# Eleven SBUF buffers start 128 bytes lower in a partition

**Trace summary.** One profiled execution on the slowest core, in us unless ns is written; L12 is line 12 of the kernel. 1 busy time (PEld: TensorE's weight loads), 2 busy tenths in 40 slices (PEclk: granted clock), 3 DMA queues, 4 the chain that ended last, 5 costly groups with the idle time before them and its releaser, 6 DMA issues.

```text
span 1186.7 us, 20934 instructions
## 1 busy us (share of the span) xinstructions
PE 1165.6 (98%) x8076; PEld 956.7 (81%) x8076; DVE 926.9 (78%) x1419; ACT 751.6 (63%) x1224; POOL 124.7 (11%) x150
## 2 busy tenths in 40 slices
PE   8999999999999999999999999999999999999998
PEld 8878888777888877788887888888888888888887
DVE  4875676777666677765657898998998988988987
ACT  2565555455555545655546787877877877877865
POOL 2123222011322200133200000000000000000000
PEclk9999999999999999999999999999999999999999
DMA  8412422842241274332209200200200200200000
GB/s 284 155 55 79 142 77 66 277 123 92 80 142 61 76 267 133 109 114 81 80 12 339 84 1 1 72 1 1 71 0 0 71 0 0 71 0 0 36 1 36
DMA packets 40721, 97.60 MB, mean 82 GB/s; under 512 B 4288, under 2 KB 4288, under 8 KB 40640
## 3 DMA queue, kind: packets, MB, share of 16 engines
q1 hardware_dynamic: 40640, 96.49, 24.2%
HBM read 83.89 MB, written 12.58 MB: 81 GB/s over the span
## 4 chain that ended last, share of the span: by engine, by line
PE 57%; DVE 1%; DMA 1%; SPq 0%; issue 0%; ACT 0%; ACTq 0%
PE ps_h L1298 7%; PE ps_h L1293 7%; PE ps_h L1294 7%; PE ps_y L1337 7%; PE ps_y L1333 7%; PE ps_y L1331 7%; PE ps_h L1186 3%; PE ps_h L1193 3%; PE ps_h L1188 3%; PE ps_y L1231 1%; PE ps_y L1236 1%; PE ps_y L1232 1%; DMA oraw<-wo_l 1%; PE ps_y L1222 0%; PE ps_y L1327 0%; PE ps_y L1325 0%
## 5 line engine op out<-in xcount | busy, mean ns | idle before, releaser
L1186 PE MATMUL ps_h<-xop,wop 128*128 128x512 f32 x504 | 197.6, 392 | 5.9 <-DVE x_raw L829 3.3
L1188 PE MATMUL ps_h<-xop,wop 128*128 128x512 f32 x504 | 196.2, 389 | 0.0
L1193 PE MATMUL ps_h<-xop,wop 128*128 128x512 f32 x504 | 156.3, 391 | 0.0
L1293 PE MATMUL ps_h<-x_split,weights 128*128 128x512 f32 x384 | 149.4, 389 | 0.0
L1294 PE MATMUL ps_h<-x_split,weights 128*128 128x512 f32 x384 | 149.4, 389 | 0.0
L1331 PE MATMUL ps_y<-weights,hid 128*128 128x512 f32 x360 | 140.0, 389 | 0.0
L1333 PE MATMUL ps_y<-weights,hid 128*128 128x512 f32 x360 | 140.0, 389 | 0.0
L1186 PEld LDWEIGHTS ps_h<-xop,wop 128*128 128x128 f32 x504 | 94.6, 188 | 29.9 <-DVE x_raw L829 5.1
L829 DVE TENSOR_TENSOR x_raw<-ps_h,probs_t 128x512 f32<-128x512 f32 x72 | 49.4, 686 | 86.3 <-PE ps_h L1193 86.2
L687 ACT ACTIVATE tmp<-ps_h 128x512 f32<-128x512 f32 x96 | 57.2, 596 | 92.4 <-PE ps_h L1298 92.4
L808 DVE TENSOR_TENSOR wop<-rawp,wop 128x448 fp32r<-128x448 f32 x144 | 87.0, 633 | 36.2 <-ACT wop L443 36.2
(11 more groups left out here) (92 smaller groups left out, 2278.3 us busy)
## 6 DMA issues: line engine op xcount, KB each, us to landing
rawp<-wgv_l SPq DMA_DIRECT2D x36, 512.0 KB, 3.6
oraw<-wo_l SPq DMA_DIRECT2D x72, 256.0 KB, 3.8
unit<-k_l SPq DMA_DIRECT2D x24, 512.0 KB, 5.2
unit<-v_l SPq DMA_DIRECT2D x24, 512.0 KB, 4.9
unit<-q_l SPq DMA_DIRECT2D x24, 256.0 KB, 3.5
x_stage<-y_dram SPq DMA_DIRECT2D x6, 1024.0 KB, 5.8
out<-stage SPq DMA_DIRECT2D x24, 256.0 KB, 2.1
braw<-wb_l SPq DMA_DIRECT2D x11, 512.0 KB, 5.7
```

The source lines that it names most:

```text
L1186: nc.tensor.matmul(dst, w_h[k], xop[:, m, 0, k, :], start=first and k == 0, stop=False, skip_group_check=True)
L1188: nc.tensor.matmul(dst, w_l[k], xop[:, m, 0, k, :], start=False, stop=False, skip_group_check=True)
L1193: last = nc.tensor.matmul(dst, w_h[k], xop[:, m, 1, k, :], start=False, stop=k == 1, skip_group_check=True)
L1293: nc.tensor.matmul(dst, lhs(c, 0), x_split[:, 0, c, :], start=(c == 0), stop=False)
```

**Timings so far.**

| what | value |
|---|---|
| median of 3 runs | 1189.63 us (1189.16 to 1196.06) |
| profiled execution, its own time | 1188.67 us |
| its span in the profile | 1186.7 us |
| PE busy | 1165.6 us (98%), 8076 matmuls |
| PEld busy | 956.7 us (81%) |
| DVE busy | 926.9 us (78%), 1419 instructions |
| ACT busy | 751.6 us (63%), 1224 instructions |
| POOL busy | 124.7 us (11%), all of it before 590 us |
| granted clock of TensorE | 1.00 |
| DMA | 97.60 MB, mean 82 GB/s |

**Computes.**

```python
# attention: batch 4, 8 heads, 768 positions, head_dim 64, 8 memory keys
for c in range(S // 32):                     # a chunk of 32 queries sees 16 keys left, 8 right
    k_full = concat([mem_k, k[l_start:r_end]]); v_full = concat([mem_v, v[l_start:r_end]])
    a = softmax(q_c @ k_full.T / sqrt(D))
    out[c] = a @ v_full
x = out as (3072 tokens, 512)
# first feed-forward layer, 512 -> 1536 -> 512
x = (sigmoid(x @ w_gate) * (x @ w_val)) @ w_out
# second feed-forward layer, 512 -> 2048 -> 512
h = x @ w_in
g = (a0 + a1*h + a2*h**2 + a3*h**3) / (1 + |b0|*|h| + |b1|*h**2 + 1e-6)
return g @ w_out2
```

**Change tried.** The 128 bytes between the end of `unit` and the start of `rawp` go, and every buffer from `rawp` on, and `stage`, which lies over `wout`, starts 128 bytes lower. The offsets of all large buffers are then multiples of 2048 (the small tables `ident`, `row_stats` and `coefs` come last). No instruction, transfer, shape or wait differs.

```diff
--- before.py
+++ after.py
@@ -78,18 +78,18 @@
         wop = at("wop", 57344, [P, 2, 2, 1792], F32R)
         hid0 = at("hid0", 86016, [P, 2, 2, 512], F32R)
         unit = at("unit", 94208, [P, 2, HP * P + CT * HP * KEYS + CT * HP * D])
-        rawp = at("rawp", 114816, [P, 2, 2048])
-        probs_all = at("probs", 131200, [P, 2, 512])
-        probs_t_all = at("probs_t", 135296, [P, 2, 512])
-        x_raw = at("x_raw", 139392, [P, 2, KT, 512])
-        hid1 = at("hid1", 155776, [P, TA, 2, 512], F32R)
-        wout = at("wout", 204928, [P, ORING, 2, 512], F32R)
-        oraw = at("oraw", 217216, [P, ORING, 512])
-        stage_a = at("stage_a", 223360, [P, 2, 512])
+        rawp = at("rawp", 114688, [P, 2, 2048])
+        probs_all = at("probs", 131072, [P, 2, 512])
+        probs_t_all = at("probs_t", 135168, [P, 2, 512])
+        x_raw = at("x_raw", 139264, [P, 2, KT, 512])
+        hid1 = at("hid1", 155648, [P, TA, 2, 512], F32R)
+        wout = at("wout", 204800, [P, ORING, 2, 512], F32R)
+        oraw = at("oraw", 217088, [P, ORING, 512])
+        stage_a = at("stage_a", 223232, [P, 2, 512])
         stage_h = at("stage_h", 86016, [P, 2, 512])
-        ident = at("ident", 227456, [P, P])
-        row_stats = at("row_stats", 227968, [P, 2, 8])
-        coefs = at("coefs", 228032, [P, 16])
+        ident = at("ident", 227328, [P, P])
+        row_stats = at("row_stats", 227840, [P, 2, 8])
+        coefs = at("coefs", 227904, [P, 16])


         x_split = at("x_split", 0, [P, 2, KT, BLK], F32R)
@@ -99,7 +99,7 @@
         x_stage = at("x_stage", 61440, [P, KT, BLK])
         braw_early = at("braw_early", 94208, [P, B_EARLY, 2, 512])
         weights = at("weights", 69632, [P, 2 * TB, 2, 512], F32R)
-        stage = at("stage", 204928, [P, 4, 512])
+        stage = at("stage", 204800, [P, 4, 512])

         ps_h = ctx.enter_context(nc.psum_tensor("ps_h", [P, 4, 512], F32))
         ps_y = ctx.enter_context(nc.psum_tensor("ps_y", [P, 4, 512], F32))
```

**Predicted.** The prediction took TensorE to bound the kernel; VectorE's 0.4 us, off TensorE's path, and ScalarE's unchanged copies summed to 0.0 to 0.4 us out of 1189.6, giving 1189.3 us, range 1186.5 to 1192.5.

**Effect.** The edit hardly moved the run time (-0.37%).

| | before | after |
|---|---|---|
| median of 10 runs | 1191.09 us (1188.73 to 1196.21) | 1186.30 us (1184.47 to 1191.88) |
| ratio of the times, 95% interval | | 0.9963 (0.9947 to 0.9979) |
| profiled execution, its own time | 1188.67 us | 1185.17 us |
| its span | 1186.7 us | 1183.2 us |
| TensorE busy | 1165.6 us | 1162.0 us |

The kernel is a little faster, by 0.37%, and the interval leaves out 1. The last two lines of the table say where the 3.5 us between the two spans came from: TensorE's idle time is the same, and its busy time is 3.6 us shorter for the same 8076 matmuls at the same granted clock, 1.00. (Busy time is the time in which at least one matmul runs; they overlap.)

The account below looks back on a forecast made before the run.

Parts of the forecast that it names:

- TensorE bounds the kernel: Whole kernel: TensorE is busy 1165.6 of the 1186.7 us of the profiled span, at a granted clock of 1.00.
- TensorE's 21.1 us of idle time are all that a change of addresses could win: TensorE's gaps: 21.1 us idle caps any gain; only waits on other engines are within reach, the largest 3.5 and 3.3 us.
- The sum is 0.0 to 0.4 us: Whole kernel: total effect from VectorE passes and ScalarE copies, 0.0 to 0.4 us out of 1189.6.
- Within 1%: Whole kernel's time: the case that it changes by no more than 1% either way, chance 0.93.
- VectorE and ScalarE take the same time at either place: Moved against unmoved buffers: two-operand VectorE pass 696 against 689 ns, ScalarE copy out of PSUM 595 against 596 ns.
- The odd 829 ns of the split of the hidden values is GpSimd's doing: VectorE's hidden-value split: 829 ns on average against 696 for the same shape, put down to GpSimd's additions, not addresses.
- The strongest way to a slower kernel, 1208.8 us by splits that fall into step: VectorE's 144 weight splits: sharing offsets modulo 2 KB costs 133 ns each, 19.2 us; slower by over 1% had chance 0.04.

**Why the prediction was wrong in one step, and where it was right.**

The main cause: a stream of matmuls on TensorE, each with a new stationary operand, ran slower where the moving and the stationary operand stood at addresses that differ modulo 256 bytes. Before the change the output weights `wout` were 128 bytes out of step with `xop`, the inputs of the first layer, and with `hid0`, one of the two buffers of its hidden values (`hid1` is the other), and a step, from one matmul's start to the next, around a product of `hid0` and `wout` took 231 to 241 ns on average, by its place in the order; after it, 226 or 227. Over the 515 steps around products on `hid0` the mean fell from 233.7 to 227.0 ns; that is 3.45 us, beside a difference of 3.5 us between the profiled spans and 4.8 us between the medians (ratio 0.9963, interval 0.9947 to 0.9979).

- *TensorE bounds the kernel.* Right: it is busy for 98% of the span, and the 3.6 us that its busy time lost show in the span, which is 3.5 us shorter. (The idle time doesn't lie only at the start and in the stages of attention and the first layer, as was said: 3.2 of the 21.1 us lie behind the last matmul. Nothing hangs on that.)
- *TensorE's 21.1 us of idle time are all that a change of addresses could win.* This is the step that failed. The idle time did not change (21.2 us after); the busy time did, from 1165.6 to 1162.0 us. The forecast took the duration of a matmul as fixed and looked for an effect of addresses in VectorE and ScalarE only, though `wout` is one of the moved buffers and TensorE reads it in 864 of its 8076 weight loads.
- *The sum is 0.0 to 0.4 us.* The term for the matmuls was missing; it was worth 3.5 us. The time forecast was 1189.3 us within 1186.5 to 1192.5, and the median measured is 1186.3, 0.2 us under that range. "Within 1%" came true, but not by this reasoning: the term left out happened to be small, as only 515 of some 8000 steps took longer, by 6.7 ns each.
- *VectorE and ScalarE take the same time at either place.* Right. The two-operand VectorE pass in the moved buffer took 696 ns before and 703 after, the ScalarE copy into a moved buffer 595 and 593. But the comparison that stood for this, a pass with all operands in moved buffers beside one with all in unmoved ones, could not have shown what turned out to matter, how two operands stand to each other: in both passes they are in step. For VectorE the passes that crossed the two layouts answer it: the weight splits that ran clear of GpSimd's instructions took 620.9 ns on average before and 620.2 after.
- *The odd 829 ns of the split of the hidden values is GpSimd's doing.* The traces bear it out. The mean stayed, at 840 ns, with the offsets of all operands at multiples of 2 KB. Before the change, all 21 passes above 0.9 us ran beside one of GpSimd's additions, and the 48 passes clear of any GpSimd instruction took 687 ns on average (47 and 687 after); three passes ran beside an addition and stayed short. The Trainium skill, SBUF — State Buffer, section "Who interferes with whom", says that a VectorE instruction with two SBUF inputs contends with a GpSimd instruction that reads SBUF; the long passes agree. No run took GpSimd's additions away.
- *The strongest way to a slower kernel, 1208.8 us by splits that fall into step.* It did not come: with all offsets at multiples of 2 KB, the 144 weight splits took 625 ns on average, in place of 633, and the 133 ns more for each appeared nowhere.

How the cause is shown. In a kernel with nothing but such matmuls, equal shifts gave 226.7 to 227.6 ns a step, and shifts that differ by 4 to 128 bytes 232.2 to 233.4, whichever of the two operands was moved. With the 128 bytes put back ahead of `wout` the kernel took 1191.05 us, and the steps on `hid1`, now out of step with `wout`, went up too, from 229.6 to 232.8 ns, which `wout`'s own address doesn't explain. With the 128 bytes put back behind `wout` it took 1187.36; those two kernels differ in `wout` and the stage buffer over it. With every buffer 128 bytes higher, so that `wout` was at its old address but in step, it took 1185.16, with steps of 226.3 to 227.5 ns.

There was a warning before the change: the page showed means of 404 and 393 ns for two lines of products on `wout` (the third, at 398, was in the groups by form), where the second layer's matmuls of the same shape, whose buffers all stood in step, showed 389. Part of that gap is something else: means of 400, 390 and 394 are left after the change. It lies in the stretches woven into attention, where some 260 of them took 406 ns on average before and 405 after, and its cause was not looked for. But between 80 and 95 us, in the chains, the same products took 392 to 404 ns each before and 389 after, and that could have been asked of the trace before.

The Trainium skill, TensorE: Matmul & The Clock Gate, section "Part 2: What happens when you issue a matmul", holds that loading the next tile's weights takes no read bandwidth from the running matmul. Here the weight loads themselves kept their 188 ns in both kernels, yet the steps depended on how the two operands' addresses stand to each other, by 5.5 to 6.7 ns of 227; the measurement decides, and by it the time of a step does depend on both operands. Whether it is read bandwidth that they share, or something else, no run here shows.

**What to carry to other kernels.**

When a kernel is bound by matmuls, compare the mean duration of the same matmul shape across lines: a few nanoseconds more on one line, times hundreds, is time on the critical path that no list of waits shows. Place the buffers that feed TensorE as moving and stationary operands at addresses that are equal modulo 256 bytes, and put small odd-sized tables behind them; measured here for float32r 128x512 matmuls alone, where it gave back 5.5 to 6.7 ns of some 233 a matmul. "This engine's idle time is all there is to win" holds only as long as its instructions keep their length.

**What the runs showed of the hardware that was not expected.**

- A shift of only 4 bytes between the operands costs as much as one of 128: 232.3 ns a step against 232.4, with 226.7 to 227.6 in step. Differences of 256, 512 and 1024 bytes cost nothing (226.7 to 226.9). All of this is float32r, 128x512, with a new stationary operand for every matmul.
- The cost is uneven from step to step but repeats: on `hid0` the step from the high to the low part of the first block took 240 or 241 ns in all 31 cases behind a chain before, and 226 or 227 in all 31 after. The neighbouring kinds of step averaged 231 to 233 before.
- The spread between runs of one kernel is larger than this effect, and goes in part with the granted clock: of twelve runs with the 128 bytes put back ahead of `wout` the five with a mean clock of 0.999 or 1.000 took 1186.9 to 1189.7 us, and the seven below that 1190.8 to 1199.6 us. The clock isn't all of it: with everything 128 bytes higher one run took 1191.68 us at 0.999, where the other six, at 0.999 or 1.000, took 1183.2 to 1186.4.
